# Seven block products for gate and value of one token group, with weight sums formed a group earlier

## Chip, core and metric

The kernel runs on one core of one Trainium2 chip. The metric is the time on the device in microseconds (us); the median of several runs counts. Engines: TensorE (PE, matrix products), VectorE (DVE), ScalarE (ACT), GpSimd (POOL), SyncE (SP, here only a queue for transfers).

## What is computed

```python
# q, k, v: 2 batches x 8 heads x 768 tokens x 64
x = linear_attention(q, k, v, lam)         # -> 1536 tokens x 512
g = x @ w_gate                             # 512 x 1536
val = x @ w_val                            # 512 x 1536
x = (g / (1 + exp(-g)) * val) @ w_out      # 1536 x 512
expert = argmax(x @ router, axis=1)        # 8 experts
out[t] = gate_w[t] * (relu(x[t] @ w1[expert[t]]) @ w2[expert[t]])
```

All is fp32 in and out. The change concerns the middle part, the gated MLP.

## The kernel before

Every fp32 product that matters is made of three products in a 32-bit matmul format that keeps fewer bits: each operand is split into a high part (a copy on ACT that rounds) and a low part (a subtraction on DVE), and high x high, high x low and low x high are added in PSUM. So each weight block and each block of tokens passes through ACT once and through DVE once before PE can use it.

The MLP runs over three token groups of 512 tokens (`NG`), and in each over twelve units (`NF1`), one for each 128 of the 1536 hidden columns. `mlp_chunk` (L319) loads the weights of a unit, 768 KB, into one of two stage buffers; SP waits until the low part of the output weights two units back is made. `split_mlp` makes the high parts `gvh` and `woh` on ACT (L958) and the low parts `gvl` and `wol` on DVE (L1260). On PE `gate_val` (L649) forms gate and value, each 3 split terms x 4 blocks of 128 of the model dimension, 512 columns of tokens at a time, into two PSUM banks, and `out_product` (L664) adds the unit's part of the output, 12 matmuls, into four other banks. PE works one unit ahead: `gate_val(f + 1)`, then `out_product(f)`. In `unit` ACT applies the sigmoid (L998), DVE multiplies it by the gate (L1287) and by the value (L1296, `hid`), ACT rounds that (`hh`) and DVE makes its low part (`hl`).

The order of work on each engine is the order of the program text. Groups 0 to 2 are `first_half(0)`, then a loop of `second_half(g)` and `first_half(g + 1, g)`, then `second_half(2)`. In the first half of a group the routing of the group before is done: `evacuate` of its four output banks, `logit_product`, `turn_logits`, `rows`, `ranks` on PE, `choose`, `find_slots`, `place_tokens` on DVE, `rows_out` and `store_rows` on ACT. The attention before it leaves tokens in `xh` and `xl`. In the expert stage after it (`hidden` L862, `outward` L875) the hidden product holds weights of 128 x 128 and streams 256 tokens. POOL (`load_chunk`, L439) loads the first expert's weights as soon as the attention has ended.

## Time and profile before

| | |
|---|---|
| median of three runs | 551.87 us (551.77 to 552.53) |
| the profiled execution | 551.6 us, span 549.9 us |
| granted PE clock | 0.999 |
| PE busy | 541.5 us, 98% of the span |
| DVE, ACT, POOL busy | 316.7, 223.7, 74.7 us |
| attention, up to the first MLP matmul | 50.4 us |
| MLP group 0, 50.4 to 148.4 | 98 us |

The profile shows one execution. Each row of a timeline gives the start, the duration, the engine, the source line, and what is written from what. Matmuls overlap, so the distance between starts tells what one costs on PE, and the duration does not.

### The profile page before, as it was taken

The page shows a single profiled execution, that of the slowest core. Times are in us where ns is not written, and L with a number is a line of the kernel's source. Part 1 is how long each engine was busy: PE and PEld are TensorE (multiplying, and loading weights), DVE is VectorE, ACT ScalarE, POOL GpSimd, SP SyncE. Part 2 cuts the span into 40 slices and gives each one's busy share as a digit, 9 for nine tenths or more (in the row PEclk, how much of TensorE's full clock was granted, in tenths as well). Part 3 has the DMA queues.
Part 4 walks back from the last instruction along what each step waited for, and adds up shares of the span by engine and source line. Part 5 has one row for each costly group of instructions (what it writes and reads, how often), then busy time and mean ns, then how long its engine had stood idle before and what let it go on. Part 6 is the DMA issues. An engine that isn't in the chain of part 4 may idle for free.

```text
span 549.9 us, 8573 instructions
## 1 busy us (share of the span) xinstructions
PE 541.5 (98%) x3255; PEld 459.3 (84%) x3255; DVE 316.7 (58%) x534; ACT 223.7 (41%) x359; POOL 74.7 (14%) x94
## 2 busy tenths in 40 slices
PE   8999999999999999999999999999999999999995
PEld 7888888888878888888788888778999999999994
DVE  7877455445455554453645667476676675766720
ACT  3115323323324343234233555266465554655511
POOL 5982000000000000000000020012220211202011
PEclk9999999999999999999999999999999999999999
DMA  8985531332213532323224554347764756655001
GB/s 299 320 280 204 186 114 62 112 116 66 108 60 113 149 105 111 114 63 108 89 102 140 172 201 149 163 157 273 267 225 165 272 186 247 214 169 203 1 27 35
DMA packets 18820, 84.49 MB, mean 154 GB/s; under 512 B 3421, under 2 KB 3421, under 8 KB 15201
## 3 DMA queue, kind: packets, MB, share of 16 engines
q1 hardware_dynamic: 13920, 71.35, 37.7%
q0 software_dynamic: 3712, 10.54, 5.5%
q10 hardware_dynamic: 1152, 2.13, 1.0%
q8 instruction: 22, 0.36, 0.3%
q14 instruction: 14, 0.11, 0.1%
HBM read 78.73 MB, written 7.39 MB: 157 GB/s over the span
## 4 chain that ended last, share of the span: by engine, by line
PE 96%; DMA 1%; issue 1%; SPq 0%; POOLq 0%; ACT 0%; POOL 0%; DVE 0%
PE bank L659 36%; PE bank L669 18%; PE bank L869 14%; PE bank L879 12%; PE bank L623 2%; PE bank L587 2%; PE bank L783 2%; PE bank L802 2%; PE bank L596 2%; PE bank L858 1%; PE bank L612 1%; DMA stage<-attn_in 1%; PE bank L695 1%; PE bank L912 1%; PE bank L680 1%
## 5 line engine op out<-in xcount | busy, mean ns | idle before, releaser
L1166 DVE TENSOR_TENSOR ewl<-stage,ewh 128x1024 fp32r<-128x1024 f32 x64 | 77.7, 1222 | 20.2 <-ACT ewh L956 20.1
L659 PE MATMUL bank<-xh,gvh 128*128 (+1 forms) x288 | 77.3, 390 | 0.0
L1287 DVE TENSOR_TENSOR sig<-bank,sig 128x512 f32<-128x512 f32 x36 | 24.8, 690 | 90.8 <-ACT sig L998 90.8
L659 PE MATMUL bank<-xh,gvl 128*128 (+1 forms) x288 | 77.0, 389 | 0.0
L659 PE MATMUL bank<-xl,gvh 128*128 (+1 forms) x288 | 77.0, 389 | 0.0
L956 ACT ACTIVATE ewh<-stage 128x1024 fp32r<-128x1024 f32 x64 | 66.9, 1054 | 1.1 <-DMA stage<-expert_w 1.0
L659 PEld LDWEIGHTS bank<-xh,gvl 128*128 128x128 f32 x288 | 54.1, 188 | 11.3
L659 PEld LDWEIGHTS bank<-xl,gvh 128*128 128x128 f32 x288 | 54.1, 188 | 11.3
L659 PEld LDWEIGHTS bank<-xh,gvh 128*128 128x128 f32 x288 | 53.8, 188 | 11.2 <-issue 0.2
L998 ACT ACTIVATE sig<-bank 128x512 f32<-128x512 f32 x36 | 21.5, 597 | 101.0 <-PE bank L659 101.0
L669 PE MATMUL bank<-hh,woh 128*128 128x512 f32 x144 | 57.3, 398 | 0.0
L956 ACT ACTIVATE hh<-hid 128x512 fp32r<-128x512 f32 x36 | 22.8, 632 | 84.7 <-DVE hid L1296 84.7
L669 PE MATMUL bank<-hh,wol 128*128 128x512 f32 x144 | 56.2, 390 | 0.0
L669 PE MATMUL bank<-hl,woh 128*128 128x512 f32 x144 | 56.1, 390 | 0.0
L1252 DVE TENSOR_TENSOR gvl<-stage,gvh 128x1024 fp32r<-128x1024 f32 x36 | 44.1, 1224 | 8.2 <-ACT gvh L956 7.9
L1111 ACT ACTIVATE ehh<-bank 128x256 fp32r<-128x256 f32 x48 | 18.5, 385 | 58.1 <-PE bank L869 58.0
L442 POOL DMA_DIRECT2D stage<-expert_w x8 | 4.6, 571 | 274.8 <-DVE ewl L1166 274.8
L1166 DVE TENSOR_TENSOR hl<-hid,hh 128x512 fp32r<-128x512 f32 x36 | 24.9, 693 | 25.1 <-ACT hh L956 25.1
L956 ACT ACTIVATE gvh<-stage 128x1024 fp32r<-128x1024 f32 x36 | 38.0, 1056 | 0.0
L879 PE MATMUL bank<-ewl,ehh 128*128 128x512 f32 x96 | 37.8, 394 | 0.0
L879 PE MATMUL bank<-ewh,ehl 128*128 128x512 f32 x96 | 37.7, 392 | 0.0
L879 PE MATMUL bank<-ewh,ehh 128*128 128x512 f32 x96 | 37.5, 391 | 0.0
(184 smaller groups left out, 852.3 us busy)
## 6 DMA issues: line engine op xcount, KB each, us to landing
stage<-expert_w SPq DMA_DIRECT2D x28, 1024.0 KB, 4.9
stage<-mlp_w SPq DMA_DIRECT2D x36, 768.0 KB, 4.4
stage<-attn_in SPq DMA_DIRECT2D x24, 512.0 KB, 5.4
stage<-expert_w POOLq DMA_DIRECT2D x8, 512.0 KB, 5.8
x_rows<-x ACTq DMA_DIRECT2D x8, 260.0 KB, 5.0
x_rows<-x SPq DMA_DIRECT2D x4, 260.0 KB, 2.4
out<-ys,idx POOLq DMA_INDIRECT x16, 4.7
gx<-x_rows,idx POOLq DMA_INDIRECT x15
```

The source lines that it names most:

```text
L587: last = mm(bank[:, S_BANK[n % 2] + z, a * CH:(a + 1) * CH], kt[z * D:(z + 1) * D, a, :], qt[z * D:(z + 1) * D, a, :], start=True, stop=True)
L596: last = mm(bank[:, O_BANK[n % 2], a * CH:(a + 1) * CH], state[n % 2][:, a, :], qs[n % 2][:, a, :], start=(a == 0), stop=False, skip_group ...
L659: last = mm(bank[:, where, :], wt[:, k, :], (xh, xl)[x][:, k, bass.ds(g * GT, GT)], start=(at == 0), stop=(at == 3 * KD - 1))
L669: last = mm(bank[:, d, :], (woh, wol)[w][f % 3][:, d * P:(d + 1) * P], (hh, hl)[x][f % 2][:, :], start=(f == 0 and n == 0), stop=True, ski ...
L869: last = mm(bank[:, H_BANK + f % 2, 0:CAP], expert_bufs(par)[w][:, f, k * P:(k + 1) * P], (exh, exl)[z][par][:, k, :], start=(at == 0), st ...
L879: last = mm(bank[:, Y_BANK + t, 0:DM], (ehh, ehl)[z][f % 2][:, t * P:(t + 1) * P], expert_bufs(par)[w][:, f, KD * P:], start=(f == 0 and n ...
L956: return nc.scalar.activation(dst, src, ACT.Copy)
L998: nc.scalar.activation(sig[:, :], bank[:, GATE_BANK, :], ACT.Sigmoid).then_inc(sig_ready, 1)
L1111: nc.scalar.activation(ehh[f % 2][:, :], bank[:, H_BANK + f % 2, 0:CAP], ACT.Relu).then_inc(ehh_ready, 1)
L1166: V.tensor_tensor(dst, src, high.bitcast(F32), ALU.subtract).then_inc(inc, 1)
L1252: V.tensor_tensor(gvl[f % 2][:, :], stage[f % 2][:, 0:GV], gvh[f % 2][:, :].bitcast(F32), ALU.subtract).then_inc(gvl_ready, 1)
L1287: V.tensor_tensor(sig[:, :], bank[:, GATE_BANK, :], sig[:, :], ALU.mult).then_inc(sg_ready, 1)
```

## The change

Group 0 is computed as before, group 1 by pairs of units, group 2 as before. Loops over groups are written out.

For a pair of units of group 1, the gate is a product of a 512 x 256 weight block and 512 tokens. Both are cut in two in each direction, and the product of the 2 x 2 blocks is formed by seven block products in place of eight (Strassen's way, in Winograd's form); the same for the value. A block product here is 3 split terms x 2 blocks of 128, streaming 256 tokens. The weight operands are three blocks as they are (`A11`, `A12`, `A22`) and four sums of blocks (`S1` to `S4`); the moving operands are three blocks of tokens as they are and four sums (`turnh`, `turnl`).

* `add`, `split_sum`: in the units of group 0, while a pair's chunks are in the stage buffers, DVE forms the four sums and ACT and DVE split them into `smix`. The four of pair 0 are in unit 0; two of pair p are in unit 2p - 1 and two in unit 2p. POOL stores them in an internal tensor `mixes` in device memory, 1 MB for two of them, and reads them back, 512 KB each, a pair ahead in group 1. A later pair's sums may be written only when the earlier pair's store has landed.
* `attention_tile`: for the four tiles of group 1, ACT also copies the tokens to `xt`. `turn` and `split_turn` form and split their sums in units 1 to 8 of group 0.
* `products`: seven products for gate and value alternately, in banks 4 to 7. Sums over products that are not kept apart are accumulated in PSUM; ACT copies three intermediate results (`keep`), DVE adds them (`odd_ready`, `even_ready`). PE waits for these copies and sums within the pair.
* The output products of a pair (`pair_out`) follow the products of the next pair. The routing of group 0 is spread over pairs 7 to 10.
* The chunks have four slots of 768 KB; chunks are loaded in pairs. POOL's load of the first expert's weights comes after the last pair's weights are split.

```diff
+        def sum_of(pair, i):
+            if pair == 0:
+                return 0
+            return 2 * pair - (1 if i in (S1, S2) else 0)
 @sync
+            sp.wait_ge(o_ready, NT - 1)
+            pair_chunks(1)
+            for u in range(2, FIRST_PAIR + 2):
+                sp.wait_ge(mwl_ready, 2 * u - 2)
+                sp.wait_ge(sums_ready, 4 * (u - 1))
+                pair_chunks(u)
 @gpsimd
+            for pair in range(PAIRS):
+                for h in range(2):
+                    pool.wait_ge(smixl_ready, 4 * pair + 2 * h + 2)
+                    pool.dma_start(mixes[pair, h], smix[:, 2 * h:2 * h + 2, :, :]).then_inc(smix_stored[h], 16)
+            for u in range(FIRST_PAIR, LAST_PAIR + 1):
+                for j in range(4):
+                    if u == FIRST_PAIR:
+                        pool.wait_ge(smix_stored[j // 2], PAIRS * 16)
+                    else:
+                        pool.wait_ge(prod_ready, product(u - 1, S1 + j, 1))
+                    pool.dma_start(smix[:, j, :, :],
+                                   mixes[u - FIRST_PAIR, j // 2][:, j % 2, :, :]).then_inc(smix_landed[j], 16)
+            pool.wait_ge(mixl_ready, mixed(LAST_PAIR, A22))
+            pool.wait_ge(pair_wol, both(LAST_PAIR, 1))
             for j in range(2):
                 load_chunk(0, j)
 @tensor
+            def products(u, free=None):
...
+                for i in range(MIXES):
+                    if i in PLACE:
+                        pe.wait_ge(mixl_ready, mixed(u, i))
+                    else:
+                        pe.wait_ge(smix_landed[i - S1], (u - FIRST_PAIR + 1) * 16)
+                    if i in turn:
+                        pe.wait_ge(turnl_ready, turn[i] + 1)
+                    for n in range(2):
+                        first = i in (A11, S1, A12)
+                        if i == A11:
+                            if u > FIRST_PAIR:
+                                pe.wait_ge((pair_sg, pair_hid)[n], both(u - 1, 1))
+                            else:
+                                pe.wait_ge((sg_ready, hid_ready)[n], PLAIN)
+                        elif i == S1:
+                            if u > FIRST_PAIR:
+                                pe.wait_ge(even_ready, both(u - 1, n))
+                            if free:
+                                free(n)
+                        elif i in (S2, S4, S3):
+                            pe.wait_ge(kept_ready, held(u, i - S2, n))
+                        elif i == A22:
+                            pe.wait_ge(odd_ready, both(u, n))
+                        where = (bank[:, Y_OF[n], HT:] if i in (S1, S4) else bank[:, Y_OF[n], 0:HT] if i == A12
+                                 else bank[:, X_OF[n], 0:HT])
+                        at = 0
+                        for w, x in split_terms:
+                            for k in range(KH):
+                                last = mm(where, mix(i, w)[:, n * KH * P + k * P:n * KH * P + (k + 1) * P],
+                                          moving[i][x][:, k, :], start=(first and at == 0),
+                                          stop=(at == 3 * KH - 1),
+                                          skip_group_check=True)
+                                at += 1
+                        last.then_inc(prod_ready, 1)
-            first_half(0)
+            for f in range(1, NF1):
+                gate_val(0, f)
+                out_product(0, f - 1)
+            products(FIRST_PAIR)
+            out_product(0, NF1 - 1)
...
+            for u in range(FIRST_PAIR + 1, LAST_PAIR + 1):
+                products(u, banks_free(u))
...
+                pair_out(u - 1, 0)
+                if u == PAIRS + 1:
+                    turn_logits(0)
+                pair_out(u - 1, 1)
+            gate_val(NG - 1, 0)
+            pair_out(LAST_PAIR, 0)
+            pair_out(LAST_PAIR, 1)
 @scalar
+            def split_sum(pair, i):
+                act.wait_ge(sums_ready, 4 * pair + i)
+                if pair:
+                    act.wait_ge(smix_stored[(i - S1) // 2], pair * 16)
+                copy(mix(i, 0), sums[i - S1][:, :]).then_inc(smixh_ready, 1)
             def attention_tile(n):
                 act.wait_ge(o_ready, n + 1)
+                if n in GROUP_1_TILES:
+                    th, at = GROUP_1_TILES[n]
+                    copy(xt[:, :, :, :].rearrange("p (h t) k c -> p t h k c", t=2)[:, th, :, :, at:at + CH],
+                         bank[:, O_BANK[n % 2], :].rearrange("p (h k i) -> p h k i", h=2, k=KH))
+            def pair(u):
...
+                for j in range(3):
+                    for n in range(2):
+                        keep(u, j, n)
+                    if j < 2:
+                        evacuate_one(2 * j)
+                    if more:
+                        if j == 0:
+                            split_mix(u + 1, A11)
+                        else:
+                            split_rows(u + 1, j - 1)
+                act.wait_ge(even_ready, both(u, 0))
+                nc.scalar.activation(even_sig[:, :], even[0][:, :], ACT.Sigmoid).then_inc(pair_sig, 1)
+                act.wait_ge(prod_ready, product(u, A22, 0))
+                act.wait_ge(odd_ready, both(u, 0))
+                nc.scalar.activation(sig[:, :], bank[:, X_OF[0], :], ACT.Sigmoid).then_inc(pair_sig, 1)
+                if more:
+                    split_mix(u + 1, A12)
+                    split_mix(u + 1, A22)
+                else:
+                    split_mlp(NG - 1, 0)
...
+                for z in range(2):
+                    act.wait_ge(pair_hid, both(u, z))
+                    copy(hh[u % 2 * 2 + z][:, :], (even[1], hid)[z][:, :]).then_inc(pair_hh, 1)
...
 @vector
+            def pair(u):
+                more = u < LAST_PAIR
+                if more:
+                    split_mix(u + 1, A11)
+                    for z in range(2):
+                        split_rows(u + 1, z)
+                for n in range(2):
+                    dve.wait_ge(prod_ready, product(u, S3, n))
+                    dve.wait_ge(kept_ready, held(u, 1, n))
+                    V.tensor_tensor(bank[:, X_OF[n], HT:], bank[:, X_OF[n], 0:HT], kept5[:, n, :],
+                                    ALU.add).then_inc(odd_ready, 1)
+                for n in range(2):
+                    dve.wait_ge(prod_ready, product(u, A12, n))
+                    dve.wait_ge(kept_ready, held(u, 2, n))
+                    V.tensor_tensor(even[n][:, :], bank[:, Y_OF[n], :], kept[:, n, :], ALU.add).then_inc(even_ready, 1)
...
             def unit(g, f, following, chunks=(), between=None, now=()):
...
                 V.tensor_tensor(hid[:, :], bank[:, VAL_BANK, :], sig[:, :], ALU.mult).then_inc(hid_ready, 1)
+                for item in now[:1]:
+                    add(*item)
                 low(hl[f % 2][:, :], hid[:, :], hh[f % 2][:, :], hh_ready, u + 1, hl_ready)
+                for item in now[1:]:
+                    add(*item)
+                for item in now:
+                    split_sum(*item)
```

## Rows read from the trace of the kernel before

**Rows 1.** The page: busy time and share by engine, GB/s in 40 slices, chain by engine.
```profile
PE 541.5 (98%) x3255; PEld 459.3 (84%) x3255; DVE 316.7 (58%) x534; ACT 223.7 (41%) x359; POOL 74.7 (14%) x94
...
GB/s 299 320 280 204 186 114 62 112 116 66 108 60 113 149 105 111 114 63 108 89 102 140 172 201 149 163 157 273 267 225 165 272 186 247 214 169 203 1 27 35
...
PE 96%; DMA 1%; issue 1%; SPq 0%; POOLq 0%; ACT 0%; POOL 0%; DVE 0%
```

**Rows 2.** Waits of PE: total us, times, longest us.
```profile
PE bank L631 <- POOL ident L374: 1.8, 1, 1.8
```

**Rows 3.** Timeline of PE, one unit of group 0: start, us, line.
```profile
96.83 1.07 PE L659 MATMUL bank<-xh,gvh 128*128 128x512 f32 x4
...
99.56 1.07 PE L659 MATMUL bank<-xh,gvh 128*128 128x512 f32 x4
...
102.28 0.39 PE L669 MATMUL bank<-hh,woh 128*128 128x512 f32 x1
...
105.00 0.39 PE L659 MATMUL bank<-xh,gvh 128*128 x1
```

**Rows 4.** Timeline of PE in the expert stage, 256 columns a matmul.
```profile
422.65 0.64 PE L869 MATMUL bank<-exh,ewh 128*128 128x256 f32 x4
423.13 0.62 PE L869 MATMUL bank<-exl,ewh 128*128 128x256 f32 x4
423.59 0.62 PE L869 MATMUL bank<-exh,ewl 128*128 128x256 f32 x4
424.04 0.39 PE L879 MATMUL bank<-ewh,ehh 128*128 128x512 f32 x1
```

**Rows 5.** Groups by line and shape: count, busy us, mean ns of one, idle before.
```profile
L659 PE MATMUL bank<-xh,gvh 128*128 x192 | 51.5, 390 | 0.0
...
L869 PE MATMUL bank<-exh,ewh 128*128 128x256 f32 x224 | 36.0, 283 | 0.0
...
L1252 DVE TENSOR_TENSOR gvl<-stage,gvh 128x1024 fp32r<-128x1024 f32 x36 | 44.1, 1224 | 8.2 <-ACT gvh L956 7.9
...
L1166 DVE TENSOR_TENSOR hl<-hid,hh 128x512 fp32r<-128x512 f32 x36 | 24.9, 693 | 25.1 <-ACT hh L956 25.1
...
L956 ACT ACTIVATE woh<-stage 128x512 fp32r<-128x512 f32 x36 | 22.4, 624 | 0.0
L998 ACT ACTIVATE sig<-bank 128x512 f32<-128x512 f32 x36 | 21.5, 597 | 101.0 <-PE bank L659 101.0
L1476 DVE SCALAR_TENSOR_TENSOR ehl<-bank,ehh 128x256 fp32r<-128x256 f32 x48 | 20.2, 421 | 23.8 <-ACT ehh L1111 23.8
L1111 ACT ACTIVATE ehh<-bank 128x256 fp32r<-128x256 f32 x48 | 18.5, 385 | 58.1 <-PE bank L869 58.0
...
L956 ACT ACTIVATE xh<-bank 128x512 fp32r<-128x512 f32 x12 | 7.2, 597 | 32.4 <-PE bank L623 32.4
```

**Rows 6.** Timeline of ACT and DVE in the unit of rows 3; idle before in brackets.
```profile
99.75 0.60 ACT L998 ACTIVATE sig<-bank 128x512 f32<-128x512 f32 x1 [3.49 <-PE bank L659]
...
102.48 0.69 DVE L1257 TENSOR_TENSOR wol<-stage,woh 128x512 fp32r<-128x512 f32 x1
...
103.08 0.69 DVE L1296 TENSOR_TENSOR hid<-bank,sig 128x512 f32<-128x512 f32 x1
```

**Rows 7.** Timeline of units 0 and 1; PE starts unit 2 at 64.20.
```profile
56.23 0.69 DVE L1296 TENSOR_TENSOR hid<-bank,sig 128x512 f32<-128x512 f32 x1 [0.97 <-PE bank L659]
...
64.20 1.07 PE L659 MATMUL bank<-xh,gvh 128*128 128x512 f32 x4
```

**Rows 8.** POOL's loads of L442 to landing; two stretches (last columns DMA share, GB/s).
```profile
DMA to landing us min/median/max: 3.8/5.8/8.0
...
8.00:16.00 8.00, 7.59 (x121) 6.76 (x122) 7.01 (x14) 3.14 (x11) 4.71 (x5) 1.00 1.03 398
16.00:24.00 8.00, 8.00 (x126) 6.97 (x122) 6.15 (x11) 1.19 (x2) 7.95 (x8) 1.00 0.89 324
```

More of the change, by code:

```diff
@@ L162, in bass_linear_attention_mlp_moe @@
         lt = sb("lt", [P, GT], F32, region2)
+        region3 = ExitStack()
+        sums += [sb(f"sums{i}", [P, GT], F32, region3) for i in range(2, 4)]
+        region3.close()
         exa = [sb(f"exa{i}", [P, KD, P], F32R, region2) for i in range(2)]
@@ L319, in mlp_chunk, with pair_chunks @@
             def mlp_chunk(s, f):
-                sp.dma_start(stage[s][:, 0:MW], mlp_w[f]).then_inc(landed[s], 16)
+                sp.dma_start(chunk_slot[s], mlp_w[f]).then_inc(landed[s], 16)
+            def pair_chunks(u):
+                for z in range(2):
+                    mlp_chunk(u % 2 * 2 + z, 2 * u % NF1 + z)
             for s in range(2):
@@ L658, in gate_val @@
                         for k in range(KD):
-                            last = mm(bank[:, where, :], wt[:, k, :], (xh, xl)[x][:, k, bass.ds(g * GT, GT)],
+                            last = mm(bank[:, where, :], wt[:, k, :], (xh, xl)[x][:, k, g * GT:(g + 1) * GT],
                                       start=(at == 0), stop=(at == 3 * KD - 1))
@@ new lines, in split_sum, with turn @@
+            def split_sum(pair, i):
+                low(mix(i, 1), sums[i - S1][:, :], mix(i, 0), smixh_ready, 4 * pair + i, smixl_ready)
+            def turn(t):
+                at, a, b = ((0, 1, 0), (1, 3, 1), (3, 3, 0), (2, 2, 3))[t]
+                if t == 0:
+                    dve.wait_ge(xh_ready, NT - 1)
+                else:
+                    dve.wait_ge(turn_ready, t)
+                V.tensor_tensor(xt[:, at, :, :], xt[:, a, :, :], xt[:, b, :, :],
+                                ALU.subtract).then_inc(turn_ready, 1)
@@ L1321, in choose @@
                 dve.wait_ge(logits_psum, fin + 1)
-                for t in range(GTT):
+                for t in range(GTT if fin else 0):
                     dve.wait_ge(x2_stored[t], fin * 16)
@@ L1410, in second_half @@
                          {HALF + 1: slots_a, NF1 - 2: rows_a}.get(f) if end else None)
-            first_half(0)
-            with dve.Fori(0, NG - 1) as g:
-                second_half(g)
-                first_half(g + 1, g)
+            for f in range(NF1):
+                now = [(pair_now, i) for pair_now in range(PAIRS) for i in (S1, S2, S4, S3)
+                       if sum_of(pair_now, i) == f]
+                unit(0, f, (0, f + 1) if 0 < f < NF1 - 1 else None, now=now)
+                if 1 <= f < 5:
+                    turn(f - 1)
+                if 5 <= f < 9:
+                    split_turn(f - 5)
+            split_mix(FIRST_PAIR, A11)
+            split_mix(FIRST_PAIR, A12)
+            for z in range(2):
+                split_rows(FIRST_PAIR, z)
+            split_mix(FIRST_PAIR, A22)
+            for u in range(FIRST_PAIR, LAST_PAIR + 1):
+                if u == PAIRS + 1:
+                    evacuate(0)
+                if u == PAIRS + 2:
+                    choose(0)
+                if u == PAIRS + 3:
+                    find_slots(0)
+                if u == PAIRS + 4:
+                    place_tokens(0)
+                    count_choices(0)
+                pair(u)
+            first_half(NG - 1, NG - 2)
             second_half(NG - 1, end=True)
```

323 lines of the change are left out of this document (278 added, 45 removed).

## Prediction, made before the result was known

> **What bounds the kernel now.** First the busy shares and the chain that ended last: TensorE (PE) is busy 98% of the span, and 96% of the chain runs through it [rows 1]. Then the waits of PE, longest first: the longest in the whole span is 1.8 us, near the start [rows 2]. Then the cadence inside a unit of group 0: the gate product takes 99.56 - 96.83 = 2.73 us, the value product 2.72 us, and the output product of the unit before it another 2.72 us (the next unit starts at 105.00) [rows 3]. So 36 matmuls of 512 columns take 8.16 us, 0.2268 us each, with nothing between them. In this MLP stage time leaves only if PE streams fewer columns, and every wait put on PE costs its full length. VectorE (DVE) and ScalarE (ACT) are busy 58% and 41%, and the transfers run near 110 GB/s in much of group 0 [rows 1]: there is room, but it has to be looked at unit by unit.
>
> **Removed from PE.** In group 1 gate and value take 2 x 24 = 48 matmuls of 512 columns for a pair of units, 48 x 0.2268 = 10.89 us. In their place stand 7 products x 2 matrices x 3 split terms x 2 blocks = 84 matmuls of 256 columns. Their price is read in the expert stage, where the hidden product also holds 128x128 weights and streams 256 columns: four take 423.59 - 423.13 = 0.46 us, 0.114 us each. The twelve matmuls from 422.65 to 424.04 take 1.39 us, 0.03 us more than half of 2.72 us, because the first group after a 512-column stretch is slower [rows 4]. 84 x 0.1134 + 0.03 = 9.56 us. The gain is 10.89 - 9.56 = 1.33 us a pair, **8.0 us** for six pairs. The output products and the routing work of group 0 (transposes, logits, ranks) are the same instructions at other places and go in at no difference.
>
> The row says that half the columns cost half the time. The Trainium skill (TensorE: Matmul & The Clock Gate, Back-to-back issue gap) says that spacing is set by weight load and matmul together, 81 ns at 128 columns and 131 ns at 512; read linearly at 256 that would be three quarters of the long one, and the 84 matmuls would take about 14.3 us, 3.4 us more than now in each pair. The trace disagrees with both numbers (114 ns at 256, 227 ns at 512), and the measurement decides.
>
> **Pairs of group 1 in the steady state.** Products 9.56 us, then two output products 5.44 us: a pair is 15.0 us on PE. DVE has 13 operations on 512 columns (0.68 to 0.69 us each) and two on 256 (0.42 us), 9.8 us. ACT has six copies of 256 columns (0.385 us), five of 512 (0.62), two sigmoids (0.60) and two copies of the hidden block (0.63), 7.9 us [rows 5]. No engine but PE is full. New are waits inside the products. Counting from the pair's first matmul, with 0.68 us for each half product and 0.2 us from a last matmul to its reader (99.56 to 99.75 [rows 3, 6]):
> the first kept copy is done at 1.3 and wanted at 2.73. The copy of Y is done at 3.0 and wanted at 4.09. The third is done at 4.5 and wanted at 5.46. The DVE sum for the odd half is done at 6.8 and wanted at 8.19. The last hidden block is done at 12.0, and its bank is wanted at 15.0 or later (12.3 in the first pair, which is followed by one output product only). The margins are 1.0 to 1.4 us inside and 0.3 us at that last place, so I take **0**; bounds 0 and 0.7 us a pair (the margins used up and one ACT copy more), 4.2 us in all. A gain here is excluded, since nothing on PE gets shorter by waiting. Queued behind the ACT copies are the weight splits of the next pair, wanted 10 us later. The routing steps of DVE fall at the start of pairs 7 to 10, about 2 us of small operations before work that is first wanted at 6.3 us: 0.
>
> **Group 0: sums of weight blocks on DVE and ACT.** A unit of DVE is 1.22 + 4 x 0.69 = 4.0 us. Each of units 1 to 10 gets two sums and two splits (2.8 us), units 1 to 8 one more operation for the turned tokens (0.7 us): 7.5 us of 8.16. Laid out along the unit, DVE ends 0.2 us before the next sigmoid is due, and the low weights of the next unit are ready some 2 us before PE wants them: no wait. The exceptions are units 0 and 1. Unit 0 gets all four sums and splits, 5.5 us, behind the hidden block at 56.23 [rows 7]. Independent DVE operations start 0.60 us apart (102.48, 103.08 [rows 6]) and dependent ones 0.70: splits end at 62.6, the gate multiply of unit 1 at 63.2, the low weights of unit 2 at 64.4, and PE wants them at 64.20 [rows 7]: **0.3 us**. In unit 1 ACT may write the first sum block of pair 1 only when the store of pair 0's has landed; behind this wait stand the sigmoid and the weight split of unit 3, which DVE and then PE wait for. The store of 1 MB is issued at 61.5. The trace shows no such store. The nearest rows are the 512 KB loads from the same queue, 3.8 to 8.0 us with 5.8 in the middle [rows 8]. Landing after 5 us costs nothing; after 8 us it comes at 69.5, the low weights of unit 3 at 73.8 instead of 72.6, **1.2 us**; after 12 us it costs 5.2. I take 8, because a load of 1.5 MB from the other queue is under way, so the bytes of two such loads and more share the 16 DMA engines. Later stores have 16 us.
>
> **The change of group.** Count from the start of the last gate/value product of group 0; the products of pair 6 could start at 8.16. The first weight block is split after the hidden block of that unit (hidden copy 6.4 to 7.0, ACT split to 7.6, DVE to 8.35): 0.24 us. The last sums are split at 2.2 and stored; the first blocks are read back in the same queue behind that store, with 1.5 MB of chunks and 1 MB of loads alongside, 3.5 MB in all. At the 324 to 398 GB/s that the trace shows in its densest stretches [rows 8] that is 9 to 11 us. The first sum block is then there at about 11 and wanted at 9.8: 1.2 us. The third (S4) needs the store landed (2.2 + 8 = 10.2) and a load of 5.8 us: 16.0, wanted at 13.7 by then: 2.3 us. Together 3.7; the ends are 0.24 (5 us and 4 us) and 9.9 (12 us and 8 us). I take **3.5 us**, near the row's median.
>
> The Trainium skill (DMA: Bandwidth & Descriptors, Anatomy of one DMA) fits such a DMA as 2.0 us + bytes / 436e3. That estimates 4.4 us for the store and 3.2 us for the load, and the block would be there at 9.8, before PE wants it; the sum would then lose only 0.5 us instead of 5.0. The rows' 5.8 us for half a megabyte stand against it.
>
> **Other parts at nothing.** Four attention tiles get a second ACT copy (0.6 us); ACT waits 32.4 us in all before its twelve copies there [rows 5], and the next reader is over 1 us away. The first expert weights, loaded before at the start of group 0, now come in the last pair of group 1, still ahead of the second half of group 2, where they are split. Reading back 2.1 MB and loading 1.5 MB a pair is 3.6 MB in 15 us, 240 GB/s, under the 324 shown [rows 8]; each block is asked for some 14 us ahead.
>
> **The sum.** -8.0 + 0.3 + 1.2 + 3.5 = -3.0 us. The profiled execution took 551.6 us, 549.9 us of it span, so it should take 548.6 (span 546.9); the median is 0.3 us above it, which gives 551.87 - 3.0 = **548.9 us**.
>
> **The rivals.**
> (a) The round trip through memory is covered: no wait but 0.5 us. 551.87 - 8.0 + 0.5 = 544.4, and up to 546.5 with half of my waits. For it: group 0 leaves the DMA engines two thirds idle. Against it: at the change of group three transfers collide. Chance 0.18.
> (b) Late copies in each pair: 0.7 us x 6 = 4.2, 553.1 us. For it: PE now waits in order on two engines, each of which serves it in order. Against it: margins of 1 us. Chance 0.14.
> (c) Slower, by one mechanism: the store and the load back at the change of group. If the store takes 12 us and the load 8, it costs 9.9 there and 5.5 at units 2 and 3, 15.4 us: 551.87 - 8.0 + 15.4 = 559.3. It decides for slower once the two places cost over 9.1 us together, a store of about 10 us. For it: half the bytes took up to 8.0 us [rows 8]. Chance 0.12.
> (d) 256 columns cost more than half. A single one of them takes 283 ns against 390 [rows 5], 73%; at 0.165 us each, 84 cost 13.9 us, 3 us more than the 48 do now, 18 us in all: 575 us with my waits. Against it stands the cadence [rows 4]. The spacing rule of the Trainium skill (TensorE: Matmul & The Clock Gate, Back-to-back issue gap) weighed above is this case. Chance 0.05.
>
> **How the numbers follow.** Forecast (546.5 to 551.0) 0.50; (a) 0.18; (b) 0.14; (c) 0.12; (d) 0.05; 0.01 for anything else. 0.2% is 1.1 us, about what a measurement can tell. Faster: 0.48 of the forecast and (a), 0.66. Same: 0.02 of the forecast, 0.08 of (b), 0.04 of (c), 0.14. Slower: the rest, 0.20. The range from 543.9 to 554.0 leaves out (d), most of (c) and the tail of (b).
>
> **What would show it.** The busy time of the 256-column matmuls at 0.114 us apart; a pair of group 1 at 15.0 us between starts; PE waiting before unit 2 (0.3 us) and unit 3 (about 1 us) of group 0, and before the first products of pair 6 (3 to 4 us, released by a DMA); no PE wait in pairs 7 to 11. I am wrong if units 3 to 10 of group 0 run over 8.2 us each (DVE full), if the pairs take over 15.2 us, or if the store takes under 5 us.

## The result, and the profile after

The changed kernel takes **563.67 us** (563.22 to 566.27), the kernel before 551.96 us (551.77 to 552.53) on the same chips: a ratio of 1.022, with a 95% interval from 1.0188 to 1.0252. The forecast was 548.9 us. The change costs 11.7 us where 3.0 us less was expected.

The page of the changed kernel: busy time and share of the span by engine, the chain by engine, and the DMA issues on the new tensor in memory (size of each, median time to landing).

```profile
span 561.9 us, 9022 instructions
...
PE 539.5 (96%) x3471; PEld 467.0 (83%) x3471; DVE 361.2 (64%) x620; ACT 252.8 (45%) x433; POOL 94.0 (17%) x130
...
PE 87%; DMA 6%; issue 2%; DVE 2%; ACT 1%; POOL 1%; SPq 0%; POOLq 0%; DVEq 0%; ACTq 0%
...
mixes<-smix POOLq DMA_DIRECT2D x12, 1024.0 KB, 8.6
smix<-mixes POOLq DMA_DIRECT2D x24, 512.0 KB, 5.6
```

Beside [rows 1]: PE is busy 2 us less although the span is 12 us longer, and its share of the chain fell from 96% to 87%. DMA took most of the difference (1% to 6%) and DVE 2%. The waits of PE (total us, times, longest us) name both; before, nothing stood above the 1.8 us of [rows 2]:

```profile
PE bank L873 <- DMA smix<-mixes: 6.4, 3, 2.9
PE bank L806 <- DVE gvl L1597: 3.5, 2, 3.4
PE bank L776 <- POOL ident L505: 1.8, 1, 1.8
```

**The first place, unit 3 of group 0.** The timeline of the changed kernel: start, duration, engine, line, tiles, and in brackets the idle time before and what ended it.

```profile
62.37 0.78 POOL L578 DMA_DIRECT2D mixes<-smix  x1 [10.23 <-DVE smix L1511]
...
72.51 1.15 ACT L1201 ACTIVATE smix<-sums 128x512 fp32r<-128x512 f32 x2 [5.65 <-DMA mixes<-smix]
73.56 0.58 ACT L1327 ACTIVATE sig<-bank 128x512 f32<-128x512 f32 x1
...
75.59 1.21 DVE L1597 TENSOR_TENSOR gvl<-stages,gvh 128x1024 fp32r<-128x1024 f32 x1
...
76.86 2.07 PE L806 MATMUL bank<-xh,gvh 128*128 128x512 f32 x4 [3.36 <-DVE gvl L1597]
78.73 1.66 PE L806 MATMUL bank<-xl,gvh 128*128 128x512 f32 x4
80.22 1.09 PE L806 MATMUL bank<-xh,gvl 128*128 128x512 f32 x4
```

It reads from bottom to top: PE waits for the low weights, DVE reaches them only after the sigmoid's multiply, ACT reaches the sigmoid only after the copy of the first sum block, and that copy waits 5.65 us for the store issued at 62.37, which landed 10.1 us later. Two stores of 1 MB and two chunks of 768 KB are on the way together, and in the last 4.5 us of that wait the DMA engines are full (share 1.04, 413 GB/s). PE's idle stretch is 3.5 us from the end of the last product at 73.33. Then comes a second cost: four matmuls take 1.87 us (78.73 - 76.86), not 0.91, and the next four 1.49. The windows (length, busy time of PE, PEld, DVE, ACT, POOL; granted clock, DMA share, GB/s) show why:

```profile
68.00:72.50 4.50, 4.50 (x22) 3.72 (x21) 0.18 (x1) 0.00 (x0) 0.00 (x0) 1.00 1.04 413
72.00:77.00 5.00, 1.64 (x8) 1.06 (x6) 3.83 (x6) 3.10 (x5) 0.53 (x1) 0.95 0.41 161
77.00:80.00 3.00, 3.00 (x8) 2.34 (x9) 2.90 (x6) 1.23 (x2) 0.00 (x0) 0.51 0.46 175
```

After the idle stretch the granted clock is 0.51, the lower of its two levels (1.2 GHz), and the unit's gate and value products take 7.03 us instead of 5.44. The wait of 3.5 us costs 5.1.

**The second place, the first products of pair 6.** PE's timeline at the change of group:

```profile
152.11 0.51 PE L873 MATMUL bank<-xh,gvh 128*128 128x256 f32 x2
...
156.28 0.51 PE L873 MATMUL bank<-turnh,smix 128*128 128x256 f32 x2 [2.47 <-DMA smix<-mixes]
...
159.02 0.50 PE L873 MATMUL bank<-turnh,smix 128*128 128x256 f32 x2 [1.05 <-DMA smix<-mixes]
...
163.58 0.50 PE L873 MATMUL bank<-xh,smix 128*128 128x256 f32 x2 [2.86 <-DMA smix<-mixes]
...
169.52 0.40 PE L873 MATMUL bank<-turnh,gvl 128*128 128x256 f32 x2
169.76 0.40 PE L814 MATMUL bank<-hh,woh 128*128 128x512 f32 x1
```

The 84 matmuls last from 152.11 to 169.76, 17.65 us, of which later pairs need 10.07: 7.6 us of waiting on blocks read back. The store of the last sums, issued at 146.18, landed after 8.8 us. The four blocks of 512 KB that pair 6 reads back took far longer than the median of 5.6 us on the page; the issues of the first two (window 146.5 to 148) and of the last two (155 to 156), with the median time to landing of each two:

```profile
smix<-mixes POOLq DMA_DIRECT2D x2, 512.0 KB, 10.6
```

```profile
smix<-mixes POOLq DMA_DIRECT2D x2, 512.0 KB, 8.9
```

The longest wait, 2.86 us, is for the third block: it was issued at 155.27, when the last store had landed, and took 8.3 us. The DMA engines are full here too:

```profile
150.00:156.00 6.00, 3.75 (x22) 2.85 (x20) 4.45 (x8) 4.42 (x9) 0.73 (x2) 1.00 1.05 387
```

**The pairs after it.** Pair 8 begins at 190.19 and its 84 matmuls end at 200.26:

```profile
190.19 0.40 PE L873 MATMUL bank<-xh,gvh 128*128 128x256 f32 x2
190.42 0.40 PE L873 MATMUL bank<-xl,gvh 128*128 128x256 f32 x2
190.66 0.40 PE L873 MATMUL bank<-xh,gvl 128*128 128x256 f32 x2
...
200.02 0.40 PE L873 MATMUL bank<-turnh,gvl 128*128 128x256 f32 x2
200.26 0.19 PE L910 MATMUL bank<-ohb,upper 128*128 128x32 bf16 x1
```

No wait stands in it, but two matmuls are 0.24 us apart: 0.120 us each, not the 0.113 read from [rows 4]. 10.07 us against 10.89 before is a gain of 0.82 us a pair, 4.9 us in all. With its two output products a pair takes 15.5 us, and more where the routing of group 0 stands in it.

**The end.** The last scatter of the result by POOL starts at 554.39, and the span ends at 561.9, 7.5 us later; before it started at 545.30, 4.6 us ahead of the end (first line the kernel before, second the changed one):

```profile
545.30 0.98 POOL L495 DMA_INDIRECT out<-ys,idx  x1 [4.47 <-ACT ys L1135]
```

```profile
554.39 0.98 POOL L640 DMA_INDIRECT out<-ys,idx  x1 [4.46 <-ACT ys L1480]
```

**The account** (after minus before, us): attention 0.5 (first MLP matmul at 50.95, not 50.45); before unit 2, 0.3; unit 3, 5.1; units 4 to 10, 0 (8.16 us each); up to pair 6, 0.2; its waits, 7.6; six pairs, -4.9; the end, 2.9. The sum is 11.7; the spans differ by 12.0, and the 0.3 us left is not traced to a place.

### The profile page after: what moved, and what is told of

Its sections match the earlier page's. It is cut to its first block, busy times and chain, and to the rows that moved or that the text cites. A ratio compares the mean times of both kernels' runs of the same rounds, so it can differ in the third digit from the quotient of the medians.

```text
span 561.9 us, 9022 instructions
## 1 busy us (share of the span) xinstructions
PE 539.5 (96%) x3471; PEld 467.0 (83%) x3471; DVE 361.2 (64%) x620; ACT 252.8 (45%) x433; POOL 94.0 (17%) x130
## 4 chain that ended last, share of the span: by engine, by line
PE 87%; DMA 6%; issue 2%; DVE 2%; ACT 1%; POOL 1%; SPq 0%; POOLq 0%; DVEq 0%; ACTq 0%
PE bank L806 20%; PE bank L814 16%; PE bank L1114 14%; PE bank L1124 12%; PE bank L873 10%; DMA mixes<-smix 3%; PE bank L1028 2%; PE bank L1047 2%; PE bank L732 2%; PE bank L741 2%; PE bank L768 2%; DMA smix<-mixes 2%; PE bank L1103 1%; PE bank L757 1%; DMA stages<-attn_in 1%
## 5 line engine op out<-in xcount | busy, mean ns | idle before, releaser
L1511 DVE TENSOR_TENSOR ewl<-stages,ewh 128x1024 fp32r<-128x1024 f32 x50 | 60.8, 1223 | 16.4 <-ACT ewh L1201 15.9
L806 PE MATMUL bank<-xh,gvh 128*128 128x512 f32 x192 | 52.7, 397 | 3.5 <-DVE gvl L1597 3.5
L1201 ACT ACTIVATE ewh<-stages 128x1024 fp32r<-128x1024 f32 x50 | 52.2, 1054 | 0.3 <-DMA stages<-expert_w 0.3
L806 PE MATMUL bank<-xl,gvh 128*128 128x512 f32 x192 | 52.0, 393 | 0.0
L806 PE MATMUL bank<-xh,gvl 128*128 128x512 f32 x192 | 51.4, 389 | 0.0
L1114 PEld LDWEIGHTS bank<-exh,ewh 128*128 128x128 f32 x224 | 33.2, 188 | 3.6
L1114 PE MATMUL bank<-exh,ewh 128*128 128x256 f32 x224 | 36.0, 283 | 0.0
L1201 ACT ACTIVATE gvh<-stages 128x1024 fp32r<-128x1024 f32 (+1 forms) x42 | 36.0, 871 | 0.0
L1929 DVE SCALAR_TENSOR_TENSOR ehl<-bank,ehh 128x256 fp32r<-128x256 f32 x48 | 20.2, 422 | 23.9 <-ACT ehh L1456 23.9
L1114 PE MATMUL bank<-exl,ewh 128*128 128x256 f32 x224 | 34.9, 278 | 0.0
```

The source lines that it names most:

```text
L806: last = mm(bank[:, where, :], wt[:, k, :], (xh, xl)[x][:, k, g * GT:(g + 1) * GT], start=(at == 0), stop=(at == 3 * KD - 1))
L1114: last = mm(bank[:, H_BANK + f % 2, 0:CAP], expert_bufs(par)[w][:, f, k * P:(k + 1) * P], (exh, exl)[z][par][:, k, :], start=(at == 0), st ...
L1201: return nc.scalar.activation(dst, src, ACT.Copy)
L1511: V.tensor_tensor(dst, src, high.bitcast(F32), ALU.subtract).then_inc(inc, 1)
L1929: V.scalar_tensor_tensor(out=ehl[f % 2][:, :], in0=bank[:, H_BANK + f % 2, 0:CAP], scalar=0.0, in1=ehh[f % 2][:, :].bitcast(F32), op0=ALU.max,
```

## The experiments

Each time below stands beside runs of the kernel before on the same chip; the intervals are of 95%.

**1. Half products alone.** Is the spacing of 0.120 us the price of 256 columns, or of the waits and signals that the products carry? The kernel before, each gate and value matmul of 512 columns split in two:

```diff
+                    for h in range(2):
+                        for w, x in split_terms:
...
+                            for k in range(KD):
+                                if at % 6 == 0 and at and 4 <= f < 8:
+                                    pe.wait_ge(free, u)
+                                last = mm(bank[:, where, h * 256:(h + 1) * 256], wt[:, k, :],
+                                          (xh, xl)[x][:, k, bass.ds(g * GT + h * 256, 256)],
...
+                                if at % 6 == 0 and f >= 8 and at < 24:
+                                    last.then_inc(halves, 1)
```

> The kernel before, with each gate/value matmul of 512 columns cut into two of 256: for either matrix 24 matmuls of 256 columns in a row, first one half of the tokens, then the other. Units 0 to 3 of each group have no wait inside those 24; units 4 to 7 have a wait (long fulfilled) before every sixth; units 8 to 11 have a semaphore increment on every sixth and no wait. In the changed kernel 84 such matmuls took 10.07 us, 0.120 us each, where I had taken 0.1134 us from the expert stage. Theory 1: a wait or an increment after every six keeps the spacing at 0.120 us, and without them it falls to 0.1134 us after the first six: 48 matmuls then take about 5.5 us in units 0 to 3 and 5.76 us in 4 to 7 (in 8 to 11 too if the increment does it). Theory 2: 256 columns cost 0.120 us wherever they are not in the expert stage: 5.76 us in all units, and 36 x 0.32 = 11.5 us more than before, 563.5 us. Theory 3: half the columns cost half the time here and the spacing in the changed kernel comes from its operands: 5.44 us in all units, 552 us.

Measured: 563.58 us, ratio 1.0212 [1.0183, 1.0242]. PE's timeline in group 0:

```profile
91.91 0.64 PE L665 MATMUL bank<-xh,gvh 128*128 128x256 f32 x4
92.39 0.64 PE L665 MATMUL bank<-xl,gvh 128*128 128x256 f32 x4
92.87 0.64 PE L665 MATMUL bank<-xh,gvl 128*128 128x256 f32 x4
```

Four matmuls take 0.48 us, 0.120 each, with waits, with increments and with neither. The price is that of the matmuls, and a unit takes 8.50 us instead of 8.16.

**2. Sums one step later.** Does the stall at unit 3 come from the sums being formed while the previous store is still on its way? The changed kernel, with each pair's sums formed one unit later:

```diff
-return 2 * pair - (1 if i in (S1, S2) else 0)
+return min(2 * pair + (0 if i in (S1, S2) else 1), 2 * PAIRS - 2)
```

> The changed kernel with one schedule altered: the four sums of pair p are formed two in unit 2p and two in unit 2p + 1 (pair 0 no longer has all four in unit 0; pair 5 has all four in unit 10). Theory 1: the 3.5 us in which PE waits before unit 3, and the half clock of 3.4 us that follows (1.6 us lost), come from ACT waiting in unit 1 for the store of pair 0's sums, with the sigmoid queued behind. With two units between a store and the next write nothing waits: PE reaches unit 4 some 5.5 us earlier, the granted clock stays at full speed there, 563.7 - 5.5 = 558.2 us. Rival: DVE and ACT are simply full in group 0 (7.5 of 8.16 us a unit and more with the waits), and the stall only moves to another unit: 562 to 564 us.

Measured: 562.93 us, 1.0201 [1.0171, 1.023]. The time is the rival's, but not its reason: units 2 to 10 run at 8.16 us each, so DVE and ACT are not full. Both stalls of units 2 and 3 are gone (they start at 64.72 and 72.88, 8.16 apart), and almost nothing is won, because the last stores move later too. PE at the change of group:

```profile
158.73 0.80 PE L871 MATMUL bank<-turnh,smix 128*128 128x256 f32 x2 [10.31 <-DMA smix<-mixes]
```

One wait of 10.3 us takes the place of the 6.4 us, and the products of pair 6 take 22.8 us instead of 17.65, about 2 us of it at the lower clock after the wait (0.50 from 158.7 to 161). The gain was given back 80 us later.

**3. Stores and loads from SyncE.** Is the software queue of GpSimd the reason that a store lands after 8 to 10 us, and that the end is longer?

```diff
-pool.dma_start(mixes[pair, h], smix[:, 2 * h:2 * h + 2, :, :])
+sp.dma_start(mixes[pair, h], smix[:, 2 * h:2 * h + 2, :, :].bitcast(F32))
...
```

> The changed kernel with the stores and loads of the sums issued by SyncE in place of GpSimd, in an order that puts the second chunk load behind none of them except where it is due later; sizes are the same. Theory 1: the end of the changed kernel is 2.9 us longer (from the landing of the last scatter to the end 4.9 against 2.0 us) because GpSimd's final drain lasts longer the more transfers it has issued in software: 7.5 us against 4.6. With 36 fewer the drain is 4.6 us again and 2.9 us are gained. The transfers themselves: if the software queue made the stores slow (8.6 us for 1 MB), they take 4.5 to 6 us now, and of the 3.5 us wait before unit 3 about 1 us is left; if the 16 DMA engines are the limit, they take 8 us as before and nothing changes there. So 560.8 us with the tail alone, 553 to 556 with both. Rival for the tail: it is the longer program (semaphores, code), and stays at 7.5 us.

Measured: 558.06 us (two runs, 556.56 and 559.55), 1.0112 [1.0048, 1.0177]. The issues of the page (size, median us to landing) and the last scatter, in a span of 557.8 us:

```profile
mixes<-smix SPq DMA_DIRECT2D x12, 1024.0 KB, 9.1
smix<-mixes SPq DMA_DIRECT2D x24, 512.0 KB, 6.0
```

```profile
553.24 0.98 POOL L650 DMA_INDIRECT out<-ys,idx  x1 [4.46 <-ACT ys L1490]
```

A store takes as long from the other queue, and the 3.5 us before unit 3 stay: the landing time is not the queue's. The end is back at 4.6 us in a program as long as the changed one, so its rival fell: the transfers issued by GpSimd lengthen its closing step. The waits of PE on blocks at the change of group fell from 6.4 to 2.6 us, but the products of pair 6 still take 14.87 us, 4.8 more than 10.07, because this wait is followed by the lower clock (start, duration; two matmuls 0.51 us apart, then 0.43):

```profile
158.00 0.71 PE L883 MATMUL bank<-turnh,smix 128*128 128x256 f32 x2 [2.58 <-DMA smix<-mixes]
158.51 0.63 PE L883 MATMUL bank<-turnl,smix 128*128 128x256 f32 x2
158.94 1.05 PE L883 MATMUL bank<-turnh,smix 128*128 128x256 f32 x4
```

In the changed kernel the waits of 2.47 and 2.86 us at the same place were followed by matmuls at full clock (1.00 from 156.28 to 159 and from 163.58 to 166). So the length of a wait alone does not tell whether the clock falls after it.

**4. Pairs from the last to the first.** Group 1 takes pair 5's weights first, whose sums still lie in the chip's memory and need neither store nor load; the others are needed a pair later.

```diff
-mlp_chunk(u % 2 * 2 + z, 2 * u % NF1 + z)
+mlp_chunk(u % 2 * 2 + z, 2 * (u if u < FIRST_PAIR else LAST_PAIR - u) + z)
...
-for pair in range(PAIRS):
+for pair in range(PAIRS - 1):
```

> The changed kernel with group 1 going through the pairs of weight blocks from the last to the first, and pair 5's sums, which are still in place at the end of group 0, used without a store and a load. Theory 1: the 7.5 us of PE waits inside the first seven products come from the round trip through memory alone; they fall to under 0.5 us, 563.7 - 7.3 = 556.4 us. Rival: loads of chunks (3 MB in that stretch) would hold PE there anyway, through ACT: 2 to 4 us of waits stay, 559 us or more.

Measured: 555.06 us (eight runs, 552.78 to 556.58, a wide spread that no trace here explains), 1.0047 [1.0022, 1.0071]. The wait on `smix<-mixes` is gone from PE's list, and the first products take 10.17 us (150.75 to 160.92). At unit 3 a wait remains, followed again by matmuls at the lower clock (0.52):

```profile
75.37 2.05 PE L804 MATMUL bank<-xh,gvh 128*128 128x512 f32 x4 [2.33 <-DVE gvl L1597]
```

The span ends 7.0 us after the last scatter. GpSimd's closing step, which runs from just before that scatter to the end, is 4.56 us in the kernel before, 7.02 with 30 more transfers on its queue and 7.51 with 36 more: 0.082 us for each transfer added. Stores of 1 MB and loads of 512 KB stand 1 to 2 in both, so the runs cannot tell a price for each transfer from a price for its size.

**5. The three edits together.**

> The changed kernel with the three edits together: sums formed two in each unit (the last four in unit 10), pairs of group 1 from the last to the first so that the last sums need no trip through memory, and stores and loads issued by SyncE. By theory 1 the terms add up: 563.7 - 7.5 (waits in the first products) - 5.1 (wait before unit 3 and the half clock after it) - 2.9 (final drain) = 548.2 us, 3.8 us less than the kernel before; what is left of the change is 84 matmuls at 0.120 us for 48 at 0.2268, 0.8 us a pair, 4.9 us. Rival: the waits move to the chunk loads of the first pairs, as they did when the sums alone were formed later, and 552 us or more stays.

Measured: 548.11 us, 0.9927 [0.991, 0.9943]; 4.1 us faster than the kernel before beside it (552.17). The waits of PE:

```profile
PE bank L782 <- POOL ident L523: 1.8, 1, 1.8
PE bank L747 <- POOL qs L556: 0.6, 1, 0.6
PE bank L881 <- DVE gvl L1519: 0.5, 1, 0.5
```

No transfer of sums stands among them, and the rival fell. What is left is the gain of the products, 0.82 us a pair or 4.9 in all, less about 2 us in this trace (of the longest of the four runs, 548.8 us): 0.7 in the attention stage, 0.4 in units 3 and 4, 0.7 before the first pair, 0.1 in its products.

**6. Two of the three.** The sums later, the pairs reversed, GpSimd issuing as in the change.

> The changed kernel with two of the three edits of all_three: sums one step later in group 0, and group 1 takes its pairs from the last to the first with the last pair's sums used in place. Stores and loads stay with GpSimd, 30 in all. If the costs simply add, this is all_three plus the longer final drain of GpSimd that reversed_pairs showed, 7.02 - 4.56 = 2.46 us: 548.1 + 2.5 = 550.6 us, PE ending as in all_three. Rival: the gain of all_three needs SyncE's issue too, since GpSimd's later issue of the loads makes PE wait in the pairs: then over 552 us, with PE waits on the loads in the pairs after the first.

Measured: 550.18 us, 0.9961 [0.9947, 0.9975], 0.4 us under the sum of the parts, which is within the interval. The waits on transfers need only the two schedule edits, and the third is worth the closing step alone.

**7. What sets 0.120 us.** The kernel before, with runs of 24 matmuls added behind the first gate and value products, and behind the last expert:

```diff
+def bench(b, weights, moving, cols=256, out_at=0, blocks=4, count=24):
+    for i in range(count):
+        mm(bank[:, b, out_at:out_at + cols], weights(i % blocks), moving(i % blocks),
+           start=(i == 0), stop=(i == count - 1), skip_group_check=True)
```

> The kernel before with runs of 24 extra matmuls on PE (nobody reads their results; their time is added to the kernel's): eleven runs after the first gate/value product of group 0, with weights from the gate or value part and tokens at columns 0, 256 and 1024 of the high or low tokens, 256 columns (one run at 128, one at 384), into the lower or upper half of a bank, over four, two or one weight block; and eight runs at the very end, with the last expert's weights and tokens. In the MLP every 256-column matmul has cost 0.120 us, with or without waits between; in the expert stage most cost 0.1134 and those of the last expert 0.118. Theory A: it is the place of the operands in memory: then the spacing differs between tokens at 0, 256 and 1024 or between the weight parts in this run, and stays as it is inside a run of one pair of operands. Theory B: it is what precedes (a pace once taken is kept until something breaks it): all runs here have the same pace, whatever they read. Theory C: it depends on the change of weight blocks: the run over one block is at 0.1134 and those over two or four at 0.120.

Measured, as the distance between starts, on gate and value weights and tokens:

| columns | 128 | 256 | 384 | 512 |
|---|---|---|---|---|
| ns | 111.7 | 120.0 | 173.3 | 226.7 |

From 256 columns up this is 13.3 ns plus 0.4167 ns a column (one column a cycle at 2.4 GHz); at 128 there is a floor. Which weights, which tokens, which half of the bank and how many blocks in turn make no difference. On the expert stage's tiles 256 columns cost 113.4, 117.8 or 120.0 ns.

**8. Which pairs of tiles.** The same, with more pairs of tiles, the two roles swapped in some, and some repeated.

> The kernel before with runs of 24 matmuls of 256 columns added in two places: ten after the first gate matmul groups of the MLP stage, twelve after the last expert. Their results are not used. Open is why 256 columns cost 120 ns in the MLP's operands, and 113, 118 or 120 ns in the expert stage's. Theory A: the spacing belongs to the pair of tiles (which tile gives the weights, which the streamed columns). Then the same pair shows the same spacing each time it returns: late in the kernel expert weights by tokens 117.8 ns both times, tokens by expert weights 113.4 ns both times, and at the MLP's start some of the pairs that swap the roles of tokens and weights fall below 120 ns. Theory B: the spacing depends on what ran before. Then the repeated pairs differ between their two places, and every swapped pair at the MLP's start stays at 120 ns. By either, the whole kernel takes about 552 + 264 x 0.118 + 240 x 0.12 = 610 to 613 us.

Measured: all ten runs on the MLP's tiles at 120.0, whichever gives the weights. Late in the kernel, weights of expert buffer 1 by tokens of buffer 1 are at 117.8 both times; either expert buffer by token buffer 0, and expert buffer 0 by either, at 113.3; expert buffer 0 by expert buffer 1, and a tile by itself, at 120. The swapped pair, tokens by expert weights of buffer 1, was at 113.4 in experiment 7 and at 117.8 here, both times. So the pair of tiles decides, but not alone; what else has a part stays open.

**9. The place in memory.** Worked out from the order and the sizes of the allocations, all weight and token tiles of the MLP start at the same place modulo 256 bytes, and the routed tokens 192 bytes after their weights. Here one of the two is read from a shifted start.

> The kernel before with runs of 24 matmuls of 256 columns whose start in the tile is moved by 8 to 192 floats (32 to 768 bytes), for the streamed tokens, for the weights, or for both; at the MLP's start on gate and value weights and tokens, late in the kernel on two experts' weights and the routed tokens. In the chip's memory every weight and token tile of the MLP starts 32 bytes past a multiple of 512 (worked out from the order and sizes of the allocations), so there all pairs agree in place modulo 512 bytes, and the routed tokens stand at 224. Theory A2: two operands that agree modulo some power of two up to 512 bytes cost 120 ns, others 113.3 ns. Then shifts of 128 floats (512 bytes) stay at 120 ns and some shift between 8 and 112 floats, 48 in particular, falls to 113.3; both shifted by 48 is 120 again; and two blocks of expert weights, 120 ns so far, fall to 113.3 with one of them shifted. Rival, region: the spacing belongs to where the tiles stand in the memory at large. Then every shift stays at 120 ns in the MLP's tiles and at 113.3 for expert weights 1 by routed tokens 0. For 512 columns the shift changes nothing by either (227 ns in the MLP, 226 to 232 among the experts, whose pairs don't agree). Time about 552 + 2 x 1.7 + 480 x 0.118 + 192 x 0.117 = 634 us.

Measured, ns at 256 columns, mean of the last 16 distances of a run, by the place of the streamed tile minus that of the weights, modulo 256 bytes:

| bytes apart | 0 | 32 | 64 | 96 | 128 | 192 |
|---|---|---|---|---|---|---|
| MLP tiles, tokens moved | 119.9 to 120.0 | 117.7 | 117.8 | 120.0 | 118.8 to 118.9 | 113.3 to 113.4 |
| MLP tiles, weights moved | 120.0 | | 117.8 | | | 117.8 |
| two blocks of expert weights | 120.0 | | 113.3 | | | 113.3 |

Shifts of 256, 512 and 768 bytes are at 0 again, and both operands shifted by 192 too (119.6). The region theory fell. Of theory A2 a part holds: some differences leave 120.0, and a difference of 0 modulo 256 stays there. But 32 and 128 bytes do not fall to 113.3 and 96 bytes does not fall at all, and the same difference, 64 or 192, is met at 113.3 and at 117.8, so the difference alone does not fix the spacing. The shift of 192 bytes makes 512 columns slower, 233.3 instead of 226.7 ns at 192 bytes, which I had not expected.

**10 and 11. Using it.** First experiment 1, then experiment 5, with 192 bytes put between weights and tokens:

```diff
+sb("gap0", [P, 48], F32, region2)
...
+sb("gap", [P, 48], F32, region1)
```

The first line is that of `halves_placed` and stands behind `gvl`, the second that of `sums_placed` and stands behind `smix`. Each kernel has one more gap of 192 bytes in front of an expert's weights.

> halves_of_512 with the tokens (and all that is allocated after the gate/value weights) moved by 192 bytes, so that streamed tokens and gate/value weights differ by 192 bytes modulo 256, the shift that spacing_bench_3 showed at 113.3 ns. Theory place: all 1,728 matmuls of 256 columns of the MLP fall from 120.0 to 113.3 ns, 1,728 x 6.7 = 11.5 us less: a unit at 8.16 instead of 8.50 us, and the kernel at 563.6 - 11.5 = 552.1 us, plus up to 2 us because the weights of every other expert stay where they were and now differ from their tokens by 128 bytes. Rival: the low spacing holds only in an undisturbed run of equal matmuls and is lost beside the writes and transfers of the real stage: 563.6 us and 120 ns.

> all_three with everything allocated after the block sums moved by 192 bytes. The four products on the sums (S1, S2, S4, S3: 48 of the 84 matmuls of a pair) now hold weights and stream tokens that differ by 192 bytes modulo 256; the three products on plain weight blocks (36 matmuls) stay in line. Theory place: 48 x 6.7 ns = 0.32 us less in each pair, products 9.76 us instead of 10.08, and the kernel 6 x 0.32 = 1.9 us faster than all_three: 546.2 us. Rival: switching between the two kinds within a pair keeps the slow pace (the first six or so of a run are at 116 to 122 ns in the benches): 548.1 us and over 10.0 us a pair.

Measured: 560.59 us (1.0155 [1.0138, 1.0171]) and **547.04 us** (0.9907 [0.9891, 0.9924]). The first is 3.0 us faster than without the gap, not 11.5; its timeline in group 0:

```profile
92.34 0.64 PE L667 MATMUL bank<-xh,gvl 128*128 128x256 f32 x4
92.81 0.64 PE L667 MATMUL bank<-xh,gvh 128*128 128x256 f32 x4
93.28 0.63 PE L667 MATMUL bank<-xl,gvh 128*128 128x256 f32 x4
```

0.47 us for four. Over the 1,728 matmuls the mean went from 119.8 to 117.3 ns (4.3 us), and the expert stage lost 1.0 us (115.6 to 116.9 ns), as foreseen for the buffer left in place. In the second the products on sums run at 117.8 and those on plain blocks stay at 119.7 to 120.0; a pair's products take 9.97 us instead of 10.07, 0.10 us and not 0.32. Place is a cause, since in `sums_placed` moving it moves the spacing of the very matmuls moved and not of the others in the same pair. But at 192 bytes there are two steady paces, 113.3 and 117.8, and the kernels mostly fall into the second. What chooses between them is open. `sums_placed` is the fastest kernel here, but its lead of 1.1 us over `all_three` lies within their intervals.

## Why the prediction was wrong, step by step

**The spacing of the products.** "84 x 0.1134": the term was mis-sized. It measured 0.120 us, 10.07 us a pair and not 9.56; 3.1 us in all. The failed step is the choice of row: [rows 4] come from another pair of tiles, 192 bytes apart where the MLP's stand at 0 (experiments 7 to 9). "Half the columns cost half the time" looked exact on rows 3 and 4 (113.4 and 226.8 ns) only because the two rows come from different places: at 0 bytes apart the pair is 120.0 and 226.7, at 192 bytes 113.3 and 233.3. Nothing in those rows could show it; a row of each size from the same tiles would have. Rival (d) had the right sign at about an eighth of its size (120.0 where it took 165, against 113.4). The rule of the Trainium skill that I set aside (TensorE: Matmul & The Clock Gate, Back-to-back issue gap) has the spacing set by weight load and matmul together, so that by its two figures a quarter of the columns costs well over a quarter of the time. The trace agrees with it in that (111.7 ns at 128 columns, 226.7 at 512). Its figures, 81 ns at 128 and 131 at 512, remain far from the 111.7 and 226.7 measured.

**Before unit 2.** 0.3 predicted, 0.34 measured.

**The store at unit 3.** The chain was the predicted one, instruction by instruction. Its size was not: 1.2 us against 5.1. The store took 10.1 us to land, not 8 (3.5 us of wait instead of 1.2; my own count gives 3.2 for 10 us), and the wait had a price of its own that no step held: 1.6 us of lower clock after it. "Every wait put on PE costs its full length" was too kind: this one cost half as much again. Experiment 2 shows the place: a sum written one unit later meets a landed store.

**The change of group.** 3.5 against 7.8 us (0.2 before, 7.6 inside). The waits are the ones named, on the blocks read back. The term that was mis-sized most is the load, not the store. The last store took 8.8 us where I took 8; the load of the third block took 8.3 us where I took 5.8, so that the block came 19.9 us after the start of the last gate product of group 0 and not 16.0. The first block came at 12.5 and not at 11, 9.5 us after its issue. The 5.8 us were the median of a row, and I used them for the most crowded stretch; the row's own longest, 8.0 us, would have been nearer. Rival (c) had the right mechanism: its 15.4 us for both places stand against 0.3 + 5.1 + 7.8 = 13.2 measured. That the totals are so near is partly luck, since it took 12 us for the store, which took 8.8 and 10.1, and had no term for the lower clock. It had a chance of 0.12. That the queue would be at fault fell with experiment 3; what remains is the transfers themselves, which share full DMA engines with the chunks (share 1.05 and 387 GB/s from 150 to 156 us). No run took the other transfers away, so that they are the cause is argued from these shares and not shown. The fit of the Trainium skill (DMA: Bandwidth & Descriptors, Anatomy of one DMA) gives an estimate of 4.4 us for the store, half of what was measured beside other transfers.

**Pairs 7 to 11.** No waits, as predicted; rival (b) didn't occur. One of my signs of being wrong did come true: the pairs take 15.5 us, over 15.2, all of it from the spacing. Units 4 to 10 stayed at 8.16 us, so DVE was not full.

**The end.** I put GpSimd's new transfers at nothing outside the two places. They lengthened its closing step by 2.9 us, all on the path, because nothing runs beside it (experiments 3, 4 and 6). No step of the prediction looked at what follows the last scatter.

**Attention.** 0.5 us later at the first MLP matmul, where I took 0. In the single traces of the other kernels that matmul starts between 50.44 us (`reversed_pairs`) and 51.24 (`mixes_on_sync`), and at 51.03 in `halves_placed`, whose attention stage has no new work. So half a microsecond there, by itself, is no evidence of a cost of the change; no run tells more.

By the account: spacing 3.1, unit 3 3.9, change of group 4.3, the end 2.9, attention 0.5, together 14.7 us between 548.9 and 563.7.

## What to carry to other kernels

A duration from a row holds for its operands, not only for its shape: take it at two sizes and from the same tiles, and ask which part doesn't shrink. A round trip through memory beside other loads should be costed, its load as well as its store, at the upper end of its rows. The place where its wait stands matters more than its length: moved alone, one stall here reappeared at the next consumer, and only the order of use (the last pair first) took it away. Look also at what stands behind the last instruction, because a queue used in the middle was paid for at the end.

## What the runs showed of the hardware

- The spacing of these matmuls (fp32 operands in the rounded format) depends on where the two operands stand to each other modulo 256 bytes: at 256 columns 120.0 ns at 0, and 113.3 or 117.8 at 64 and at 192; at 512 columns 226.7 at 0 and 233.3 at 192.
- 128 columns cost 111.7 ns, hardly less than 256.
- After 3.4 us without work PE ran at 0.51 of its clock at first, which cost 1.6 us more. Waits of 2.3 and 2.6 us in two other kernels were followed by the lower clock too, waits of 2.5 and 2.9 us in the changed kernel were not.
- GpSimd's closing step grew by 0.082 us for each transfer added to its queue, 2.9 us for 36. For the same transfers issued by SyncE it did not grow.
- A store of 1 MB from the chip's memory landed after 8.6 us from GpSimd's queue and 9.1 us from SyncE's (medians). A load of 512 KB had a median of 5.6 us, and 8.3 to 11.7 us where the DMA engines were full.
